# Resident K, Q and first output weights, Q loaded through a second DMA queue, and weight preparation spread over the steps

## What was changed

K and Q get a place of their own in SBUF for the whole lead-in, so their loads wait for nothing; K is issued on SyncE's queue and Q on ScalarE's. The last rows come in seven pieces of two rows or one, and the sums of squares are folded before TensorE adds them up, with one matmul in place of four for each quarter. `w_in1`, `w_out1` and the first tokens are loaded right behind K, also without waits. The staging buffers for the forms go from three to six. The scores are copied out of PSUM by ScalarE, and the reciprocal norms are read from PSUM. The memory of the lead-in is reused by the odd spans' token splits, which wait for the last first-block weight split. Weight preparation goes at most one group a step: three groups ahead of step 0 and five in steps 0 to 4, and for the second block forms in steps 41 to 48 and output weights in steps 42 to 49; the next span's tokens are then moved to other steps of spans 0 and 5. In the first block the gate of tile K22 moves from one VectorE operation to a Relu and a Square on ScalarE.

```diff
-    SLOTS = 3
-    SLOT = 2 * GROUP * C
-    NORM_ROW = 2
+    CHUNK = 2 * GROUP * C
+    WHOLE = 9
+    PIECES = ((9, 0, 2), (9, 2, 2), (10, 0, 2), (10, 2, 2), (11, 0, 1), (11, 1, 1), (11, 2, 1))
+    NORM_PIECE = 4
+    REST_AT = (11, 3)
+    REST_ITEM = 2 * (WHOLE - 1)
+    PIECE_ITEM = REST_ITEM + 1
+    ITEMS = PIECE_ITEM + len(PIECES)
...
-    STAGES = 3
-    PRE_FORMS = 4
-    WPREP_AT = {42: 0, 43: 1, 45: 2, 47: 3, 48: 4, 50: 5, 51: 6, 53: 7}
+    STAGES = 6
+    FORMS_AT = {**{n: 3 + n for n in range(5)}, **{41 + g: STEPS + g for g in range(STEPS)}}
+    WO_AT = {0: (1,), 1: (2, 3), 2: (4,), 3: (5,), 4: (6, 7), **{42 + g: (STEPS + g,) for g in range(STEPS)}}
...
+        with nc.sbuf_tensor("early", [P, 66 * W], f32) as early:
+            chunks = early[:, 0:KQ_LOADS * CHUNK].rearrange("p (k s r c) -> p k s r c", k=KQ_LOADS, s=2, r=GROUP)
+            wo1_raw = early[:, 48 * W:56 * W].rearrange("p (g f n) -> p g f n", g=STEPS, f=2)
+            sq = early[:, 58 * W:62 * W].rearrange("p (i n) -> p i n", i=2)
+            ssum = early[:, 62 * W:66 * W].rearrange("p (s r c) -> p s r c", s=2, r=GROUP)
+            early_stage = [early[:, a * W:(a + 2) * W].rearrange("p (j n) -> p j n", j=8) for a in (44, 46, 56)]
...
-        slots = work[:, 0:SLOTS * SLOT].rearrange("p (s n) -> p s n", s=SLOTS)
...
-        stage = [work[:, a * W:(a + 2) * W].rearrange("p (j n) -> p j n", j=8) for a in (18, 12, 14)]
+        work_stage = [work[:, a * W:(a + 2) * W].rearrange("p (j n) -> p j n", j=8) for a in (18, 12, 14)]
+        stage = [work_stage[0]] + early_stage + work_stage[1:]
...
-            for c in range(KQ_LOADS):
-                if c >= SLOTS:
-                    slot_free(c - SLOTS)
-                load_kq(c)
+            for r in range(GROUP):
+                load_rows(0, r, 1, row_loaded[r])
+            for c in range(1, WHOLE):
+                load_rows(c, 0, GROUP, chunk_loaded[c])
                 if c == 1:
                     sp.dma_start(tau_t[:, :], tau.partition_broadcast(P)).then_inc(tau_loaded, 16)
-            slot_free(KQ_LOADS - 3)
+            sp.dma_start(chunks[0:REST, REST_AT[0], 0, REST_AT[1], :], k[ROWS * P:TOKENS, :]).then_inc(rest_loaded, 16)
+            for i, (c, r, rows) in enumerate(PIECES):
+                load_rows(c, r, rows, piece_loaded[i])
             load_x(0)
-            slot_free(KQ_LOADS - 2)
-            sp.dma_start(wi1_raw[:, 0, :], w_in1[0:P, :]).then_inc(wi1_loaded, 16)
-            slot_free(KQ_LOADS - 1)
-            sp.dma_start(wi1_raw[:, 1, :], w_in1[P:C, :]).then_inc(wi1_loaded, 16)
-            load_wo(0)
+            for b in range(STEPS // 2):
+                cols = slice(b * W, (b + 1) * W)
+                sp.dma_start(wi1_raw[:, :, cols], w_in1[:, cols].rearrange("(i p) n -> p i n", p=P)).then_inc(wi1_loaded[b], 16)
+            for b in range(STEPS // 2):
+                sp.dma_start(wo1_raw[:, 2 * b:2 * b + 2],
+                             w_out1[2 * b * C:2 * (b + 1) * C, :].rearrange("(g f p) n -> p g f n", p=P, f=2)).then_inc(wo1_loaded[b], 16)
             load_x(1)
-            for i in range(1, STEPS):
...
+                if s == 1 and j == B11:
+                    act.wait_ge(fa_ready, STEPS)
+                    act.wait_ge(wo_ready, STEPS)
...
+            def square(n, kk, w):
+                act.wait_ge(relu_ready[kk], n + 1)
+                wait(act, g_ready[kk], n)
+                nc.scalar.activation(gate_t[:, kk, 0:w], relu_t[:, 0 if kk == K22 else 1, 0:w],
+                                     ACT.Square).then_inc(gate_ready[kk], 1)
...
+            for r in range(GROUP):
+                load_q(0, r, 1, row_loaded[r])
+            for c in range(1, WHOLE):
+                load_q(c, 0, GROUP, chunk_loaded[c])
+            act.dma_start(chunks[0:REST, REST_AT[0], 1, REST_AT[1], :], q[ROWS * P:TOKENS, :]).then_inc(rest_loaded, 16)
+            for i, (c, r, rows) in enumerate(PIECES):
+                load_q(c, r, rows, piece_loaded[i])
...
-            round_x(0, B11)
-            round_x(0, B21)
-            act.wait_ge(qinv_summed, 1)
-            nc.scalar.activation(qinv, qinv_ps, ACT.Copy).then_inc(qinv_ready, 1)
+            act.wait_ge(scored, 1)
+            for m in range(CB):
+                nc.scalar.activation(raw[:, m, :], score_ps[m], ACT.Copy).then_inc(raw_ready, 1)
...
+            X_FIRST = {5: (B11, B21, T1), 6: (T2, T3, B22), 7: (T4,)}
+            X_CHANGE = {0: (B11,), 1: (B21,), 2: (T1,), 3: (T2,), 4: (T3,), 5: (B22,), 6: (T4,)}
...
+                    relu(n, K22, w)
+                    square(n, K22, w)
...
+            sum_forms(0)
             for j in (T2, T3, B22, T4):
                 rest_x(0, j)
-            sum_forms(0)
+            rest_forms(0)
             sum_forms(1)
-            rest_forms(0)
             rest_wo(0)
+            rest_forms(1)
             sum_forms(2)
-            rest_forms(1)
-            sum_forms(3)
             rest_forms(2)
-            rest_wo(1)
-            sum_forms(4)
...
+                if n in FORMS_AT:
+                    sum_forms(FORMS_AT[n])
                 rest_g(n, K11, w)
-                if n < 2:
-                    sum_forms(PRE_FORMS + 1 + 2 * n)
-                    rest_forms(PRE_FORMS + 2 * n)
-                    rest_wo(2 + 2 * n)
-                    if n == 0:
-                        sum_forms(PRE_FORMS + 2)
-                    rest_forms(PRE_FORMS + 1 + 2 * n)
-                    rest_wo(3 + 2 * n)
-                elif n < 4:
-                    rest_wo(4 + n)
-                if s + 1 < SPANS:
-                    for piece, j in X_AT.get(g, ()):
+                for i in WO_AT.get(n, ()):
+                    rest_wo(i)
+                if n in FORMS_AT:
+                    rest_forms(FORMS_AT[n])
+                x_pieces = (X_FIRST if s == 0 else X_CHANGE if s == PAIRS - 1 else X_AT).get(g, ()) if s + 1 < SPANS else ()
+                if n not in FORMS_AT:
+                    for piece, j in x_pieces:
                         piece(s + 1, j)
-                if n in WPREP_AT:
-                    sum_forms(STEPS + WPREP_AT[n])
-                    rest_forms(STEPS + WPREP_AT[n])
-                    rest_wo(STEPS + WPREP_AT[n])
                 add22(n, w)
+                if n in FORMS_AT:
+                    for piece, j in x_pieces:
+                        piece(s + 1, j)
...
-                    gate(n, K22, w)
...
-                pe.wait_ge(square_added, 2 * (KQ_LOADS - 1))
+                pe.wait_ge(square_added, ITEMS)
                 for side in range(2):
                     for m in range(CB):
                         col = side * CB + m
-                        for r in range(GROUP):
-                            last = nc.tensor.matmul(normsq_ps[:, col:col + 1], ssum[:, side, r, m * P:(m + 1) * P],
-                                                    ones[:, 0:1], start=(r == 0), stop=(r == GROUP - 1))
+                        last = nc.tensor.matmul(normsq_ps[:, col:col + 1], ssum[:, side, 0, m * P:(m + 1) * P],
+                                                ones[:, 0:1], start=True, stop=True)
...
+            pe.wait_ge(rest_loaded, 32)
+            score(*REST_AT, REST, False, False)
+            for i, (c, r, rows) in enumerate(PIECES):
+                if i == NORM_PIECE:
+                    square_sums()
+                pe.wait_ge(piece_loaded[i], 32)
+                for j in range(r, r + rows):
+                    last = score(c, j, P, False, i == len(PIECES) - 1)
+            last.then_inc(scored, 1)
...
```

More of the change, by code:

```diff
@@ L61, in base @@
         return (s % PAIRS) * PAIR
[L63 to L69, removed]
     ctx = ExitStack()
@@ L129, in channel_attention_mlps @@
         aw_ps = [[bank_x[0], bank_x[1]], [bank_y, bank_z], [sums[0][0], sums[1][0]], [sums[0][1], sums[1][1]]]
-        slot_loaded = [sem(f"slot_loaded{i}") for i in range(SLOTS)]
         row_loaded = [sem(f"row_loaded{i}") for i in range(GROUP)]
-        wi1_loaded = sem("wi1_loaded")
+        chunk_loaded = [sem(f"chunk_loaded{i}") for i in range(WHOLE)]
+        rest_loaded = sem("rest_loaded")
+        piece_loaded = [sem(f"piece_loaded{i}") for i in range(len(PIECES))]
+        wi1_loaded = [sem(f"wi1_loaded{i}") for i in range(STEPS // 2)]
+        wo1_loaded = [sem(f"wo1_loaded{i}") for i in range(STEPS // 2)]
         tau_loaded = sem("tau_loaded")
@@ L142, in channel_attention_mlps @@
         scored = sem("scored")
+        sums_begun = sem("sums_begun")
         squared = sem("squared")
+        sums_folded = sem("sums_folded")
         square_added = sem("square_added")
@@ L184, in relu_count @@
         def relu_count(n, kk):
-            return n + 1 if kk == K21 else n - HALF_N + 1
+            return n + 1 if kk in (K21, K22) else n - HALF_N + 1
         block = ctx.enter_context(nc.Block())
@@ L191, in _, with load_rows @@
             k_rows = k[0:ROWS * P, :].rearrange("(p r) c -> p r c", p=P)
```

(150 more changed lines are left out.)

69 lines of the change are left out of this document (30 added, 39 removed).

## The computation

```python
qn = q / (np.linalg.norm(q, axis=1, keepdims=True) + 1e-06)   # norm over the tokens
kn = k / (np.linalg.norm(k, axis=1, keepdims=True) + 1e-06)
s = kn.transpose(0, 2, 1) @ qn / tau                          # 256 x 256
a = softmax(s)
x = v @ a                                                     # 6080 x 256
h = x @ w_in1;  y = (np.maximum(h, 0) ** 2) @ w_out1
h = y @ w_in2;  out = (h * np.clip(h + 3, 0, 6) / 6) @ w_out2
```

## The kernel as it stood

| quantity | value |
|---|---|
| measured, median of 3 | 1097.08 us (1095.89 to 1100.52) |
| profiled execution, own time | 1099.62 us |
| profiled execution, span | 1097.8 us |
| TensorE (PE) busy | 1056.4 us, 96% |
| VectorE (DVE) busy | 807.7 us, 74% |
| ScalarE (ACT) busy | 672.9 us, 61% |
| PE busy from 80 to 120 us | 23.87 of 40 us, 78 matmuls |
| PE busy from 500 to 700 us | 188.31 of 200 us, 834 matmuls |
| mean of one VectorE gate on 128x512 | 686 ns |
| mean of one ScalarE rounding of a gate on 128x512 | 625 ns |

### Its profile

The page is one execution under the profiler, slowest core; times in us unless marked ns, Lnnn a source line. Parts: engine busy times, 40 slices in busy tenths (PEclk is TensorE's granted clock), DMA queues, the critical chain, the costliest instruction groups (busy, mean ns, idle before and its releaser), DMA issues.

```text
span 1097.8 us, 13494 instructions
## 1 busy us (share of the span) xinstructions
PE 1056.4 (96%) x4584; PEld 868.1 (79%) x4584; DVE 807.7 (74%) x1276; ACT 672.9 (61%) x1178; POOL 0.9 (0%) x8
## 2 busy tenths in 40 slices
PE   7995899999999999999899999999999999999998
PEld 6844688888888888888787777888888888888887
DVE  3567776776776777767887887887887877777665
ACT  4455555665655556556565766766766766766655
POOL 0000000000000000000000000000000000000000
PEclk9976899999999999999999999999999999999999
DMA  7821110010010010010120210010010010000000
GB/s 253 278 96 29 29 39 11 28 39 21 19 39 33 7 36 39 1 58 1 59 77 20 75 59 1 39 39 1 39 39 1 39 37 1 39 1 1 39 1 37
DMA packets 20405, 46.62 MB, mean 42 GB/s; under 512 B 1776, under 2 KB 11120, under 8 KB 20080
## 3 DMA queue, kind: packets, MB, share of 16 engines
q1 hardware_dynamic: 20336, 45.75, 12.3%
HBM read 33.29 MB, written 12.45 MB: 42 GB/s over the span
## 4 chain that ended last, share of the span: by engine, by line
PE 86%; DVE 6%; ACT 3%; DMA 2%; issue 2%; SPq 0%; DVEq 0%; ACTq 0%
PE sums L799 14%; PE sums L801 14%; PE sums L800 14%; PE bank_x L774 8%; PE bank_x L776 7%; PE bank_x L775 7%; PE bank_y L774 4%; PE bank_y L775 4%; PE bank_y L776 4%; PE sums L736 3%; PE bank_z L774 2%; PE bank_z L775 2%; PE bank_z L776 2%; ACT fa_hi L329 1%; DVE fa_lo L551 1%
## 5 line engine op out<-in xcount | busy, mean ns | idle before, releaser
L377 ACT ACTIVATE g_hi<-work 128x512 fp32r<-128x512 f32 (+1 forms) x384 | 235.7, 625 | 156.3 <-DVE work L582 134.7
L594 DVE SCALAR_TENSOR_TENSOR g_lo<-work,g_hi 128x512 fp32r<-128x512 f32 (+1 forms) x384 | 261.7, 682 | 57.7 <-ACT g_hi L377 52.5
L799 PE MATMUL sums<-g_hi,wo_hi 128*128 128x512 f32 (+1 forms) x768 | 298.1, 388 | 0.0
L800 PE MATMUL sums<-g_lo,wo_hi 128*128 128x512 f32 (+1 forms) x768 | 298.0, 388 | 0.0
L801 PE MATMUL sums<-g_hi,wo_lo 128*128 128x512 f32 (+1 forms) x768 | 297.9, 388 | 0.0
L774 PE MATMUL bank_x<-xf_hi,fa_hi 128*128 128x512 f32 (+1 forms) x384 | 152.4, 397 | 27.8 <-DVE work L570 23.1
L367 ACT ACTIVATE work<-work 128x512 f32<-128x512 f32 (+1 forms) x144 | 90.4, 629 | 141.1 <-DVE work L570 96.9
L799 PEld LDWEIGHTS sums<-g_hi,wo_hi 128*128 128x128 f32 x768 | 144.6, 188 | 29.3 <-DVE g_lo L594 0.5
L800 PEld LDWEIGHTS sums<-g_lo,wo_hi 128*128 128x128 f32 x768 | 144.4, 188 | 29.0
L801 PEld LDWEIGHTS sums<-g_hi,wo_lo 128*128 128x128 f32 x768 | 144.4, 188 | 29.0
L776 PE MATMUL bank_x<-xf_hi,fa_lo 128*128 128x512 f32 (+1 forms) x384 | 150.7, 392 | 0.0
(11 more groups left out here) (89 smaller groups left out, 1071.6 us busy)
## 6 DMA issues: line engine op xcount, KB each, us to landing
work<-k SPq DMA_DIRECT2D x10, 512.0 KB, 3.9
work<-q SPq DMA_DIRECT2D x10, 512.0 KB, 4.7
work<-vT SPq DMA_DIRECT2D x5, 1024.0 KB, 5.1
yT<-work SPq DMA_DIRECT2D x10, 512.0 KB, 2.6
work<-yT SPq DMA_DIRECT2D x5, 1024.0 KB, 5.2
outT<-work SPq DMA_DIRECT2D x10, 512.0 KB, 2.6
work<-w_out SPq DMA_DIRECT2D x16, 256.0 KB, 3.1
work<-w_in SPq DMA_DIRECT2D x2, 1024.0 KB, 5.9
```

The source lines that it names most:

```text
L377: nc.scalar.activation(g_hi[:, kk, 0:w], gate_t[:, kk, 0:w], ACT.Copy, scale=(1.0 if n < HALF_N else 1.0 / 6.0)).then_inc(g_hi_ready[kk], 1)
L594: nc.vector.scalar_tensor_tensor(out=g_lo[:, kk, 0:w], in0=gate_t[:, kk, 0:w], scalar=(1.0 if n < HALF_N else 1.0 / 6.0), in1=g_hi[:, kk, ...
L799: nc.tensor.matmul(out, w_hi, a_hi, start=first, stop=False)
L800: nc.tensor.matmul(out, w_hi, a_lo, start=False, stop=False)
```

## A guess before measuring

The prediction took TensorE to bound the kernel, with gains only in the lead-in and the passage between blocks. Its terms, 7 + 16 + 9 = 32 us, gave 1065 us, with a range of 1052 to 1081 us.

## On the chip

New time over old: 0.9708, so faster.

| | before | changed |
|---|---|---|
| median, us | 1097.52 (1095.89 to 1100.52) | 1065.54 (1064.61 to 1067.59) |
| ratio | 1 | 0.9708, 95% interval 0.9682 to 0.9734 |
| span of the profiled execution, us | 1097.8 | 1063.2 |
| PE busy, us | 1056.4 | 1038.9 |
| VectorE busy, us | 807.7 | 780.3 |

What follows compares the result with a forecast made beforehand.

Steps and rivals of the forecast that it cites:

- TensorE bounds the kernel and the steady loop doesn't change: Steady loop, 200 to 300 us: TensorE never waits and does 443 matmuls, so the change can't shorten it.
- Norms 7 us earlier and the product at 58 us: Lead-in, first part: norms about 7 us earlier, first product with w_in1 near 58 us instead of 65.2; gain 7 us.
- 16 us from VectorE's work at steps 0 and 1: Lead-in, second part, 80 to 100 us: three groups ahead and one a step stop weight splits delaying TensorE; gain 16 us.
- 9 us at the passage: Passage from first to second block: about 13 us lost before, steps 41 to 49 stay near VectorE's limit; gain 9 us.
- The K22 gate costs nothing on ScalarE: First-block steps: ScalarE gets about 1.25 us more, VectorE 0.69 us less, both under TensorE's share; no cost likeliest.
- the rival: K22 gate's two ScalarE operations delay TensorE 1 us in each of 48 steps: 48 us lost, 1113 us; slower 0.02.

## Afterwards

### Why the time was right and its three terms were not

**The main cause.** The changed kernel took 1065.54 us where the kernel before took 1097.52 us, a ratio of 0.9708. These 32.0 us come from two places where TensorE waited for VectorE, and none come from earlier norms. In the profiled executions, by the start times of the 96 steps, 20.7 us are gained between the first product with `w_in1` and step 9, and 14.0 us between steps 39 and 55. Their sum of 34.7 us is above 32.0 us mainly because the kernel before was profiled in an execution 2.1 us above its median.

In the first place, the larger part came from VectorE and ScalarE waiting less for loads and for free buffers. With the order of preparation of both blocks and the K22 gate all put back, 13.1 us of the gain stayed. Loading the first block's output weights through one slot again then took 8.9 us of it away, and going back to three staging buffers another 4.1 us. That left 1097.27 us, a ratio of 0.9999 to the kernel before. The three schedules together are thus worth the other 19.0 us: with the first block's order alone put back the kernel lost 4.5 us, and with the second block's alone 17.2 us, when TensorE waited 12.0 us in eight waits again. From their intervals, each of these differences is known to 2 to 3.5 us. In the kernel of 1097.27 us K and Q still had their own places, with the second queue, the folded sums and the later token splits, so all these together brought nothing that can be measured.

**TensorE bounds the kernel and the steady loop doesn't change: right.** Between steps 9 and 39 both kernels take 306.00 us, 10.20 us a step.

**Norms 7 us earlier and the product at 58 us: wrong.** The product started at 65.22 us, as before at 65.19. The prediction took the shorter sum (it did shrink, from 5.42 to 1.84 us) and the missing waits for slots, and put the cost of issuing Q's loads at nothing for ScalarE, the engine that also makes the squares. ScalarE was held by its 20 issues until 21.4 us, then took 1.28 us for a table load (`ACT_TABLE_LOAD`) that the kernel before made at 0.73 us, and its first square came at 22.9 us instead of 7.7. From there the sums of squares ran almost back to back on VectorE until 55.1 us (busy 10.00 of the 10 us from 30 to 40), with TensorE waiting 8.0 us for them. With Q's loads on SyncE's queue and nothing else changed, the first square came at 8.3 us, the product at 55.4 us, and the kernel took 1057.21 us, 8.2 us less (by ratios, 0.9633 against 0.9708). So the expected 7 us were there, and the second queue ate them. A small part of them is the clock: after the 8.0 us wait the eight matmuls that sum the squares took 1.84 us, at a granted clock of 0.50 from 55 to 58 us (the 1.2 GHz level), and without the wait 0.95 us, at 1.00 from 40 to 50 us (the 2.4 GHz level).

The Trainium skill says of this, in "DMA: Bandwidth & Descriptors", section "Issuing engines are not separate DMA queues", that loads started by several engines run on the same 16 DMA engines and that spreading them saves only the sequencer's time to start them. The traces agree on the rate: 399, 381 and 374 GB/s on one queue and 408, 386 and 384 GB/s on two, in the three stretches from 10 to 40 us. The page adds that this time is usually small beside the transfer itself; here the 20 issues lasted 20.7 us on ScalarE, so the measurement decides.

**16 us from VectorE's work at steps 0 and 1: right in kind, too small, and the wrong part of the change.** It was 20.7 us in the traces. The prediction gave it all to the new order (three groups ahead, one a step). With the old order alone put back, the whole kernel lost only 4.5 us. The larger part was in the old kernel's waits, under the very stretch that I read as VectorE's work: VectorE was busy 7.12 of the 10 us from 90 to 100, and in the first steps it waited 5.2 us for roundings of output weights, which waited 5.7 us for a load that the single slot had held back; ScalarE waited 5.0 us for free staging buffers. The removals measured 8.9 and 4.1 us by the ratios, and 5.6 and 4.0 us in the traces from the product to step 9. With the order that is 17.5 us by the ratios; later token splits alone gave 1.2 us on the old kernel, inside its interval.

The traces show what the 20.7 us consist of. TensorE's idle time in this stretch fell from 16.1 to 4.0 us, and the cost of its lower clock, estimated from busy time and granted clock, from 9.0 us to nothing; the rest is equal within 0.3 us. TensorE idled 7.2 us at the end of step 0, and the granted clock was 0.50 from 90 to 100 us, the 1.2 GHz level, where the changed kernel had 1.00, the 2.4 GHz level. So a wait of TensorE cost more than its own length here: the matmuls around it were slow too. Not all of the 9.0 us is an effect of the change. With the same code from the start to step 9, another trace lost 4.4 us to the clock and took 115.57 us for the stretch, where the changed kernel's trace took 112.28 us. The eight matmuls that open the product took 5.89 us in the old kernel and 3.67 us in the changed one, but 6.30 us in that other trace.

**9 us at the passage: right in kind, too small.** It was 14.0 us in the traces, and 17.2 us by the run with this part alone put back. The wrong part is the deduction: the prediction saw about 13 us of work missing in the old kernel and took off four, since the crowded steps 41 to 49 would keep a part of the loss. They kept almost none: TensorE waited 0.3 us from 480 to 700 us, with VectorE busy 45.46 of the 50 us from 500 to 550. Before, a step with preparation took up to 13.7 us, and the light steps between made up only a part: a heavy and a light step took 11.96 and 8.87 us, 20.83 us together, where two steps of the same width without such work take 19.50 us in the last span. TensorE was idle for 11.7 us of this stretch, and the lower clock cost an estimated 1.7 us. In each of these eight steps VectorE also stood idle for ScalarE's rounding of the forms, 8.2 us in all against 0.8 us in the changed kernel, which forms a group's sums before other work and splits the next tokens behind the addition that TensorE waits for. Which of these moves brought how much wasn't tested: they were put back together.

**The K22 gate costs nothing on ScalarE: right.** With the gate back on VectorE the ratio was 0.9704 against 0.9708. That is also the verdict on the rival, a 48 us loss from that gate.

**The sum.** The terms 7, 16 and 9 met 0, 20.7 and 14.0. A time of 1065 us came out by luck, because a missed gain and two undersized ones cancelled; the price of one more microsecond anywhere in the lead-in could not have been read from this sum.

### What to carry to other kernels

Loads issued from an engine that also computes cost that engine its time at the start: count how long the issues last with the DMA engines full, not one free issue, and put the loads on an engine that has nothing else to do. Where TensorE waits for VectorE, follow VectorE's own idle time before calling it VectorE work: here a single slot for weights and a short ring of staging buffers together weighed more than the order of the operations (8.9 and 4.1 us against 4.5 us). Count for a wait of TensorE also what it costs at the lower clock around it: in the old kernel's first steps that was an estimated 9.0 us on top of 16.1 us of idle time. And where preparation for the next stage is slipped into a full loop, try one equal portion for each step: a step over the limit was only partly paid back by the light one behind it.

### What the runs showed of the hardware

Issues took longer while the DMA engines were busy. On ScalarE's queue the first 12 loads, of 128 and 512 KB, were issued in 6.94 us, 0.58 us each. The last seven, of 256 and 128 KB, took 13.16 us, 1.9 us each, and the 16 DMA engines were busy all that time (share 1.01 from 10 to 20 us); seven on SyncE's queue took 12.60 us at the same time. ScalarE made nothing in between. What holds an issue back, and from how many loads on, wasn't tested. One queue and two moved the data at rates within 3% of each other.

In the kernel before, the granted clock was 0.50, the 1.2 GHz level, from 90 to 100 us, after TensorE had been busy for 5.51 of the 10 us ahead of it. From 115 to 120 us the kernel before did 10 matmuls in 4.09 us at 0.50, and the changed kernel 24 in 5.00 us at 1.00. In one stretch of ten traces, 112 to 133 us long, from the first product with `w_in1` to step 9, TensorE's idle time and the cost of its lower clock, estimated from busy time and granted clock, explain the differences in length to 0.5 us.
